# Score levels of a recurrent attention as 64-column blocks in place of 32-column blocks

## What was changed

Levels 0 to 4 and the bonus use one matmul for each head pair and batch over all 64 steps of the chunk, on a 128*64 part of the array, instead of two over 32 steps on 128*32 parts. The results lie in two areas of 256 columns in a PSUM bank that take turns (`LCOL`), and the masks (`mask`, `diag_mask`) are 64 steps wide. VectorE copies the masked results straight into the whole of `att`: what lies outside the masks is not written by levels 0 to 4, and the diagonal copy comes after level 4 instead of level 0. `place` on ScalarE and `clear_scores` on GpSimd are gone. The bonus matmuls come after the levels, since their columns are now shared with the odd levels. Level 5 itself is unchanged. The tables that order the work are adapted (not shown).

```diff
-LCOL, FCOL = (256, 128), 384
+LCOL, FCOL = (256, 0), 128
...
             def bonus(u, h):
 
                 pe.wait_ge(bonus_ready[h], u + 1)
-                wait(pe, state_ready, u)
+                pe.wait_ge(level_taken[h], scores_taken(u, 3 if u >= G else 1))
                 for q in range(2 * HX * h, 2 * HX * (h + 1)):
-                    for n in range(T // BK):
-                        o, c = q * T + n * BK, q // 2 % HX * 2
-                        last = mm(flex[block_rows(q % 2 * 2 + n), h, c:c + 2], ruk[:, o:o + BK], heads[:, :], start=True, stop=True)
+                    c = q // 2 % HX * 2
+                    last = mm(flex[half_rows(q % 2), h, c:c + 2], ruk[:, q * T:(q + 1) * T], heads[:, :], start=True, stop=True)
                 last.then_inc(bonus_mm[h], 1)
...
                     if l < IN_BK:
-                        for n in range(T // BK):
-                            o, c = q * T + n * BK, LCOL[l % 2] + q // 2 % HX * BK
-                            last = mm(score_bank(u, l, h)[block_rows(q % 2 * 2 + n), c:c + BK], left[:, o:o + BK],
-                                      right[:, :, o // 2:(o + BK) // 2], start=True, stop=True)
+                        o, c = q * T, LCOL[l % 2] + q // 2 % HX * T
+                        last = mm(score_bank(u, l, h)[half_rows(q % 2), c:c + T], left[:, o:o + T],
+                                  right[:, :, o // 2:(o + T) // 2], start=True, stop=True)
...
             def pair_scores(u, l, h):
 
-                pairs = BK >> (l + 1)
-                dst = att[:, HX * h:HX * (h + 1), :, BK:T].rearrange("p x i (n two m) -> p (x i) n two m", two=2, m=1 << l)[:, :, :, 1, :]
-                src = score_bank(u, l, h)[:, LCOL[l % 2]:LCOL[l % 2] + HX * BK].rearrange("p (x n m) -> p x n m", x=2 * HX, m=1 << l)
-                off = BK - 2 * pairs
+                pairs = T >> (l + 1)
+                dst = att[:, HX * h:HX * (h + 1)].rearrange("p x i (n two m) -> p (x i) n two m", two=2, m=1 << l)[:, :, :, 1, :]
+                src = score_bank(u, l, h)[:, LCOL[l % 2]:LCOL[l % 2] + HX * T].rearrange("p (x n m) -> p x n m", x=2 * HX, m=1 << l)
+                off = T - 2 * pairs
                 keep = mask[:, off:off + pairs].bitcast(U32).unsqueeze(1).unsqueeze(3).broadcast_to([P, 2 * HX, pairs, 1 << l])
                 v.wait_ge(level_mm[h], level_count(u, l | 1))
...
                 if l == 0:
+                    wait(v, y_mm, u)
+                else:
+                    v.wait_ge(level_taken[h], scores_taken(u, l) - 1)
+                if l == IN_BK - 1:
                     v.wait_ge(bonus_mm[h], u + 1)
-                    wait(v, att_cleared, u * 2)
-                else:
-                    v.wait_ge(level_taken[h], scores_taken(u, l) - 1)
                 e.copy_predicated(dst, keep, src).then_inc(level_taken[h], 1)
-                if l == 0:
+                if l == IN_BK - 1:
                     v.wait_ge(level_taken[h], diagonal_taken(u) - 1)
-                    e.copy_predicated(att[:, HX * h:HX * (h + 1), :, BK:T].rearrange("p x i t -> p (x i) t"),
-                                      diag_mask[:, :].bitcast(U32).unsqueeze(1).broadcast_to([P, 2 * HX, BK]),
-                                      flex[:, h, 0:2 * HX].unsqueeze(2).broadcast_to([P, 2 * HX, BK])).then_inc(level_taken[h], 1)
+                    e.copy_predicated(att[:, HX * h:HX * (h + 1)].rearrange("p x i t -> p (x i) t"),
+                                      diag_mask[:, :].bitcast(U32).unsqueeze(1).broadcast_to([P, 2 * HX, T]),
+                                      flex[:, h, 0:2 * HX].unsqueeze(2).broadcast_to([P, 2 * HX, T])).then_inc(level_taken[h], 1)
...
-            def place(u, h):
-
-                xs = slice(HX * h, HX * (h + 1))
-                s.wait_ge(level_taken[h], scores_taken(u, IN_BK - 1))
-                for b2 in range(2):
-                    rows = block_rows(2 * b2)
-                    a(att[rows, xs, :, 0:BK].rearrange("p x i t -> p (x i) t"),
-                      att[rows, xs, :, BK:T].rearrange("p x i t -> p (x i) t"), ACT.Copy).then_inc(placed[h], 1)
-
             def take_level5(u, h):
 
                 s.wait_ge(level_mm[h], level_count(u, LEVELS - 1))
-                s.wait_ge(placed[h], u * 2 + 2)
+                s.wait_ge(level_taken[h], diagonal_taken(u))
...
-            def clear_scores(u):
-                pool.wait_ge(y_mm, u + 1)
-                for h in range(2):
-                    pool.wait_ge(k_ready[h], level_count(u, LEVELS - 1))
-                wait(pool, root_ready, u * 2)
-                wait(pool, state_decayed, u)
-                for b2 in range(2):
-                    e.memset(att[block_rows(2 * b2), :, :, BK:T].rearrange("p x i t -> p (x i) t"), 0.0).then_inc(att_cleared, 1)
```

More of the change, by code:

```diff
@@ L57 @@
[L57 to L62, removed]
+    {"load_w": 2, "load_odd": 16, "load_k": 9, "repack": 12, "load_r": 4, "load_v": 17, "keep": {9: 0, 10: 5, 11: 7, 12: 13, 14: 14, 13: 15},
+     "load": {11: 1, 12: 3, 13: 6, 14: 8, 16: 10, 15: 11}},
@@ new lines @@
+    {"load_w": 13, "load_odd": 10, "load_k": 16, "repack": 19, "load_r": 5, "load_v": 20, "keep": {15: 3, 16: 6, 17: 7, 19: 9, 18: 12, 20: 14, 21:
+     15, 22: 18}, "load": {17: 0, 18: 1, 20: 2, 19: 4, 21: 8, 22: 11, 23: 17}, "load_w2": {16: 21}},
+    {"load_w": 2, "load_odd": 13, "load_k": 8, "repack": 11, "load_r": 1, "load_v": 12, "keep": {23: 3}, "load_w2": {17: 0, 19: 4, 18: 5, 20: 6,
+     21: 7, 22: 9, 23: 10, 24: 14, 25: 15, 26: 16}},
+    {"load_w": 2, "load_odd": 3, "load_k": 9, "repack": 10, "load_r": 0, "load_v": 14, "store": 11, "load_w2": {4: 1, 3: 4, 5: 5, 6: 6, 8: 7, 7:
+     8, 9: 12, 10: 13}},
@@ L63 @@
+    {"load_w": 4, "load_odd": 1, "load_k": 8, "repack": 10, "load_r": 6, "load_v": 12, "load_w2": {12: 0, 11: 2, 13: 3, 14: 5, 15: 7, 17: 9, 16:
+     11, 18: 13}},
 ]
 PE_AT = [
-    {"level": ((3, 0), (4, 6), (5, 9), (8, 11), (10, 13), (12, 14)), "bonus": (2, 7), "k_natural": 15, "output": 16, "state": 17, "read_state": 1},
-    {"level": ((1, 0), (4, 6), (10, 12), (11, 13), (15, 14), (16, 17)), "bonus": (5, 3), "k_natural": 19, "output": 22, "state": 26, "read_state": 21,
-     "hidden1": ((2, 7), (8, 9)), "ln": (18, 20), "narrow": (23, 24, 25)},
@@ L68 @@
[L68 to L79, removed]
@@ L80 @@
-    {"level": ((1, 0), (5, 3), (9, 10), (12, 11), (19, 21), (20, 22)), "bonus": (6, 4), "k_natural": 30, "output": 33, "state": 41, "read_state": 32,
-     "hidden1": ((7, 8), (17, 18)), "ln": (28, 36), "narrow": (38, 39, 40), "up": (2, 14, 16, 24, 26, 29, 34, 37), "down": (13, 15, 23, 25, 27, 31,
-     35, 42)},
+    {"level": ((2, 0), (3, 5), (4, 7), (6, 10), (8, 12), (11, 14)), "bonus": (9, 13), "k_natural": 15, "output": 16, "state": 17, "read_state": 1},
+    {"level": ((1, 0), (3, 4), (8, 10), (9, 11), (13, 12), (14, 16)), "bonus": (15, 17), "k_natural": 19, "output": 22, "state": 26, "read_state":
+     21, "hidden1": ((2, 5), (6, 7)), "ln": (18, 20), "narrow": (23, 24, 25)},
@@ new lines @@
+    {"level": ((3, 7), (9, 10), (15, 19), (16, 23), (20, 26), (21, 27)), "bonus": (22, 28), "k_natural": 32, "output": 35, "state": 38,
+     "read_state": 34, "hidden1": ((2, 4), (13, 14)), "ln": (31, 36), "narrow": (39, 40, 41), "up": (1, 5, 8, 12, 18, 24, 29, 37), "down": (0, 6,
+     11, 17, 25, 30, 33, 42)},
+    {"level": ((3, 7), (4, 8), (10, 11), (12, 13), (19, 22), (20, 23)), "bonus": (21, 24), "k_natural": 31, "output": 34, "state": 37,
+     "read_state": 33, "hidden1": ((1, 5), (15, 16)), "ln": (29, 36), "narrow": (39, 40, 41), "up": (2, 6, 9, 18, 25, 28, 30, 38), "down": (0, 14,
+     17, 26, 27, 32, 35, 42)},
@@ new lines @@
+    {"level": ((4, 2), (7, 3), (11, 12), (14, 13), (22, 19), (23, 20)), "bonus": (24, 21), "k_natural": 31, "output": 34, "state": 38,
+     "read_state": 33, "hidden1": ((6, 9), (17, 18)), "ln": (30, 36), "narrow": (39, 40, 41), "up": (0, 5, 10, 16, 25, 28, 32, 37), "down": (1, 8,
+     15, 26, 27, 29, 35, 42)},
+    {"level": ((1, 2), (5, 9), (8, 12), (14, 13), (21, 20), (22, 24)), "bonus": (23, 25), "k_natural": 31, "output": 34, "state": 38,
+     "read_state": 33, "hidden1": ((4, 7), (16, 17)), "ln": (27, 35), "narrow": (39, 41, 42), "up": (3, 6, 10, 19, 26, 29, 32, 37), "down": (0, 11,
+     15, 18, 28, 30, 36, 40)},
@@ L83 @@
+    {"level": ((1, 0), (4, 3), (7, 8), (10, 9), (17, 20), (18, 21)), "bonus": (19, 22), "k_natural": 30, "output": 33, "state": 41, "read_state":
+     32, "hidden1": ((5, 6), (15, 16)), "ln": (28, 36), "narrow": (38, 39, 40), "up": (2, 12, 14, 24, 26, 29, 34, 37), "down": (11, 13, 23, 25, 27,
+     31, 35, 42)},
 ]
 DVE_AT = [
-    {"bonus": (0, 3), "carry": ((1, 5), (4, 7), (6, 10), (11, 15), (16, 18), (23, 33)), "w_products": 2, "scores": ((9, 13), (12, 19), (14, 21), (17,
-     22), (20, 24)), "output": 30, "state": 32, "x_low": 34, "piece": {0: 25, 1: 26, 2: 27, 3: 28, 4: 29, 5: 31}, "masks": 8},
@@ L87 @@
```

(97 more changed lines are left out.)

9 lines of the change are left out of this document (removed).

## What the kernel has to compute

```python
B, H, S, D = 4, 8, 768, 48
for t in range(S):
    kt, vt, rt, wt = k[:, :, t], v[:, :, t], r[:, :, t], w[:, :, t]
    cur = einsum('bhd,bhe->bhde', u[None] * kt, vt)
    y[:, :, t] = einsum('bhd,bhde->bhe', rt, state + cur)
    state = wt[:, :, :, None] * state + einsum('bhd,bhe->bhde', kt, vt)
x = y as [3072 tokens, 384]
h = x @ w_in                      # 384 -> 1024
solu = h * softmax(h)
x = layernorm(solu) * g_ln @ w_out          # 1024 -> 384
x = relu(x @ w2_in) ** 2 @ w2_out           # 384 -> 2048 -> 384
```

## Where the time went without the edit

| | |
|---|---|
| median of 3 runs | 798.7 us |
| profiled execution, span | 793.5 us |
| its own time among the runs | 794.38 to 799.0 us |
| PE (TensorE matmul) busy | 749.8 us, 95% |
| DVE (VectorE) busy | 494.6 us, 62% |
| ACT (ScalarE) busy | 445.3 us, 56% |
| POOL (GpSimd) busy | 158.0 us, 20% |
| PE instructions | 10624 |

### One profiled run, no edit

How to read it: one execution, slowest core, us unless ns; L and a number is a source line. 1 busy time by engine, 2 the same in 40 slices (tenths; PEclk the granted TensorE clock), 3 DMA queues, 4 the chain that set the end, 5 groups by cost and what they waited for, 6 DMA issues and landing times.

```text
span 793.5 us, 25802 instructions
## 1 busy us (share of the span) xinstructions
PE 749.8 (95%) x10624; PEld 634.6 (80%) x10624; DVE 494.6 (62%) x1075; ACT 445.3 (56%) x967; POOL 158.0 (20%) x242
## 2 busy tenths in 40 slices
PE   2669989999999999999999999999999999999997
PEld 2549778778897888888788888788888788888886
DVE  6795986866658657647747646755746852543333
ACT  5786875765656736644745645664664672433322
POOL 5342240231321312211312120321320310000000
PEclk9988999999999999999999999999999999999999
DMA  6606725945543560632542543534354333344652
GB/s 177 216 23 196 257 71 198 331 185 198 192 147 121 194 220 34 241 138 89 201 163 90 179 161 127 200 112 143 103 193 146 120 121 126 119 159 143 212 192 91
DMA packets 34021, 125.54 MB, mean 158 GB/s; under 512 B 5104, under 2 KB 10608, under 8 KB 33904
## 3 DMA queue, kind: packets, MB, share of 16 engines
q1 hardware_dynamic: 33264, 123.13, 44.4%
q10 hardware_dynamic: 640, 0.75, 0.4%
HBM read 105.39 MB, written 17.30 MB: 155 GB/s over the span
## 4 chain that ended last, share of the span: by engine, by line
PE 81%; DMA 6%; DVE 5%; ACT 4%; issue 3%; SPq 2%; DVEq 0%; ACTq 0%
PE hid L667 24%; PE acc L684 23%; PE flex L648 11%; PE flex L617 10%; PE flex L547 4%; PE flex L631 3%; DMA w<-split_w 2%; PE flex L587 2%; PE flex L574 2%; PE flex L562 1%; ACT att L1056 1%; ACT r_right L1056 1%; PE flex L598 1%; SPq L405 1%; DVE r_t L839 1%
## 5 line engine op out<-in xcount | busy, mean ns | idle before, releaser
L667 PE MATMUL hid<-y_hi,w 128*128 128x512 f32 (+1 forms) x624 | 202.6, 382 | 1.6 <-DMA w<-split_w 0.8
L684 PE MATMUL acc<-g_hi,w 128*128 128x512 f32 (+1 forms) x624 | 199.9, 380 | 1.9 <-DVE g_lo L928 1.3
L1291 POOL TENSOR_TENSOR k_t<-k_t,w_up 128x256 f32<-128x256 f32 x120 | 86.2, 734 | 296.0 <-PE flex L547 253.6
L924 DVE TENSOR_TENSOR act<-act 128x512 f32<-128x512 f32 (+1 forms) x104 | 70.0, 673 | 113.4 <-ACT g_hi L1056 113.2
L667 PEld LDWEIGHTS hid<-y_hi,w 128*128 128x128 f32 x624 | 115.0, 188 | 25.2 <-DMA w<-split_w 2.2
L684 PEld LDWEIGHTS acc<-g_hi,w 128*128 128x128 f32 x624 | 114.9, 188 | 24.3 <-issue 2.1
L1056 ACT ACTIVATE r_right<-r_t 64x256 f32<-64x256 f32 x240 | 100.1, 417 | 34.9 <-DVE r_t L839 31.8
L667 PE MATMUL hid<-y_lo,w 128*128 128x512 f32 (+1 forms) x312 | 116.7, 374 | 0.0
L684 PE MATMUL acc<-g_lo,w 128*128 128x512 f32 (+1 forms) x312 | 116.7, 374 | 0.0
L1056 ACT ACTIVATE act<-hid 128x512 f32<-128x512 f32 (+1 forms) x104 | 58.6, 564 | 97.7 <-PE hid L667 97.2
L648 PE MATMUL flex<-ln_hi,out_hi 128*128 128x256 f32 x288 | 81.6, 283 | 0.0
(11 more groups left out here) (114 smaller groups left out, 1200.3 us busy)
## 6 DMA issues: line engine op xcount, KB each, us to landing
w<-split_w SPq DMA_DIRECT2D x88, 768.0 KB, 4.5
split_w<-w SPq DMA_DIRECT2D x16, 768.0 KB, 6.0
r_t<-in_rT SPq DMA_DIRECT2D x11, 512.0 KB, 6.7
w_t<-in_wT SPq DMA_DIRECT2D x11, 512.0 KB, 5.2
k_t<-in_kT SPq DMA_DIRECT2D x11, 512.0 KB, 6.4
v_n<-in_vN SPq DMA_DIRECT2D x12, 384.0 KB, 3.9
out<-o_stage SPq DMA_DIRECT2D x5, 768.0 KB, 4.3
o_stage<-in_w2in SPq DMA_DIRECT2D x16, 192.0 KB, 3.7
```

Of the source, the lines that this page charges most:

```text
L667: last = mm(hid[:, cols], w2[:, step % RING, w, k * P:(k + 1) * P], y[:, k, cols], start=n == 0, stop=n == len(terms) - 1)
L684: last = mm(acc[:, d, cols], w2[:, step % RING, w, rows], gx[:, step % 2, cols], start=j == 0 and n == 0, stop=j == final and n == 2, skip ...
L924: e.tensor_tensor(act[:, step % 2, cols], act[:, step % 2, cols], act[:, step % 2, cols], ALU.mult).then_inc(g_ready, 1)
L1291: e.tensor_tensor(halves(k_t[K_BUF[l + 1]][:, half(h)], l)[:, :, 0, :], left, right_w, ALU.mult).then_inc(k_ready[h], 1)
```

## On the chip

Change in run time: +3.7%.

With the change the kernel takes 825.1 us (median of 4 runs, 824.14 to 826.58) against 796.5 us for the kernel before in the same comparison (4 runs, 794.14 to 799.0): 28.6 us more, ratio 1.037 with a 95% interval of 1.0332 to 1.0408. It is slower, as forecast, but by three times the 9 us forecast, and it lies above the range.

A forecast was written before the change was run, and what follows sets the result against it. TensorE, busy for 95% of the span, was taken to set the end. Levels +13 us, bonus -3 and the rest -1 summed to +9, about 808 us, range 780 to 820 us; chance 0.52 of over 1% slower.

The forecast's parts named there:

- Where the time goes: TensorE, busy for 95% of the span, sets the end; the score levels stand in its chain between the large matmuls.
- The price of a level: Score levels on TensorE: 64 streamed columns over two tiles add 0.08 to 0.14 us each, 10 to 17 us.
- The forecast's own loss: Small tiles on TensorE run at 60 to 80% of four at once; a level 0.49 us, at best 0.43.
- The price of the bonus: Bonus matmuls on TensorE: bound by their number, so halving gives back 0.1 to 0.17 us, 24 times, 2 to 4 us.
- The opposite case: TensorE instructions cost 10.8 ns each: levels and bonus 24 us less, 775 us; chance of over 1% faster 0.28.
- All the rest about zero (1 us less): Off TensorE: masked copies perhaps +18 us, block moves 20 us less, clearing gone; about cancelling in the first 100 us.

## Review

### Why the forecast was wrong in size

The forecast was 808 us, slower by 9 us through TensorE; the change made it 28.6 us slower. Two steps failed. The small matmuls on the tiles of 64 columns were priced at 13 us more for the score levels and 3 us less for the bonus; TensorE's timeline has 24 us more and 5 us more, and put alone into the kernel before they cost 17.0 us. Everything else was put at 1 us less, and is some 12 us more.

**Where the time goes: TensorE, in the score matmuls. Right for the larger part.** The main cause of the outcome is the tile of 64 columns. With nothing but the matmuls of the levels and the bonus put on 128*64 tiles (the levels with 32 streamed columns), in the order and with the copies of the kernel before, the kernel took 813.0 us against 795.9 us, 17.0 of the 28.6 us, and TensorE's busy time rose by 28.9 us of the 35.4 us that the change adds. Half the instructions is no gain when one on a 64-wide tile starts 34 ns after the last and one on a 32-wide tile 10.8 ns after. Whether it is the loaded columns that cost this, or that two tiles take turns in place of four, was not separated. The Trainium skill, page "TensorE: Matmul & The Clock Gate", section "LDWEIGHTS (loading the stationary operand)", says that a load's time grows with its columns alone; the trace agrees in direction, though what it shows is the distance between starts, and that is three times as long with twice the columns.

**The price of a level: mis-sized.** The forecast took the streamed columns as the limit, 54 ns for 64 of them over two tiles, 27 to 31 ns an instruction, so 0.08 to 0.14 us more a level and 10 to 17 us in all. The level went from 0.345 to 0.545 us, 0.20 us more and 24 us over 120 levels. The forecast's own loss was also left small: it read small tiles as running at 60 to 80% of full overlap and then allowed 27 of 31 ns, 87%. With 80% the same reckoning gives 34 ns and 0.54 us, what was measured, but by luck, as it gives 17 ns for 32 streamed columns on such a tile. The streamed columns were the wrong limit: with 32 of them in place of 64 on the same 64-wide tiles the kernel took 825.8 us instead of 825.1 us, and an instruction 33 ns instead of 34. So "slower" came out as forecast, but the limit that it was worked out from is not the one that set it.

**The price of the bonus: wrong in sign.** It was taken to be bound by the number of instructions, so that half of them give back 2 to 4 us. A bonus went from 0.34 to 0.56 us, 24 times, 5 us more. With 2 streamed columns it shows the cost of the width by itself: 35 ns on 64 columns, 10.6 ns on 32. The kernel before had 10.6 ns with 2 streamed columns and 10.8 ns with 32 on the same 32-wide tile, so its streamed columns were not the limit there; whether the width or the count of instructions was, its rows did not tell. The Trainium skill, page "TensorEngine Tiling (Array Packing)", section "Instruction Overhead", says that a matmul with one streamed column takes as long as one with 60; that is what the 64-wide tile shows (33 to 35 ns with 2, 32 and 64 in the new order), while on the 32-wide tile 64 columns took 16 ns and 32 took 10.8 ns.

**The opposite case, that an instruction costs 10.8 ns whatever its columns: did not come.** It took the number of instructions as the limit and gave 775 us. It holds for 2 and for 32 streamed columns, but only within 32-wide tiles.

**All the rest about zero (1 us less): wrong, some 12 us more.** The masked copies grew by 209 ns each and not by 150, and with the diagonal copy (450 to 737 ns) VectorE gained 29 us, not 18. In the changed kernel TensorE stands behind such a copy five times, 2.3 us in all, once for 1.1 us near 112 us of the span, and twice, 2.8 us in all and before 117 us, behind VectorE's making the low part of the squared activations of the second feed-forward layer. It also waits once for 3.0 us for the load of `r_right`, an input of the score levels, where the kernel with wide tiles alone waits 1.2 us. The rest of the change, all but the width of the tiles, costs 825.1 - 813.0, some 12 us; the other 32 streamed columns of the levels are in it, an estimated 2 us from 0.545 against 0.53 us a level. By the traces (one execution each) the changed kernel falls 7.0 us behind the one with wide tiles alone before chunk 3 (counted from 0) and 6.4 us later, 1.6 us in two chunks; of these 1.6 us the four groups of short matmuls have 2 x (7.2 - 6.9) = 0.6 us (6.9 us is 1.05 + 1.96 + 1.99 + 1.90 in the run with wide tiles alone) and the wait for the copy 0.3 us. How much of the 12 us is due to the wider copies and how much to the later place of the bonus was not separated and stays open. The freed time of ScalarE (19 us) and GpSimd (12 us) brought nothing that can be seen.

**The parts do not add.** Undoing both widths inside the changed kernel gave nothing (825.5 us), though TensorE was busy for 28.8 us less; undoing that of the levels alone gave 8.6 us (816.5 us). With both undone TensorE's idle time rose by 26 us: 12.0 us in the first 130 us, and from 200 us on 7.6 us in gaps in the middle of short matmuls with no semaphore to wait for and 5.0 us waiting for the weights of the second feed-forward layer. In the new order levels 4 and 5 and the bonus stand together, 160 instructions in a row when the tiles are narrow and 96 when they are wide; in the old order up to 128 narrow ones stand in a row. That so many short instructions outrun their supply while weights are loaded would explain the gaps, but this is argued, not shown; what is shown, by one execution of each kernel, is the idle time of this kind over the whole span. In the new order it is 18.4 us with both narrow, 8.8 us with narrow levels, and 2.6 us with both wide; in the old order it is 5.1 us with both narrow, 4.9 us with wide levels (2.8 us of it in other short matmuls), and 1.0 us with both wide.
